# Second perceptron: down-projection blocks spread one behind each product, and ScalarE's order of copies and squares

### What is the reference?

```python
# attention: batch 8, heads 8, sequence 576, head size 64, chunks of 64
x = attn_out.transpose(0, 2, 1, 3).reshape(4608, 512)

def _moe_ref(x, w_in, w_out):          # first perceptron, 512 -> 2048 -> 512
    h = x @ w_in
    r = np.maximum(h, 0.0)
    return (r * r) @ w_out

def _moe2_ref(x, w_in, w_out):         # second perceptron, 512 -> 2048 -> 512
    h = x @ w_in
    beta = 1.0
    neg = h <= -beta
    pos = h >= beta
    g = np.where(pos, h, np.where(neg, 0.0, (h + beta) ** 2 / (4.0 * beta)))
    return (g @ w_out).astype(np.float32)
```

### What was edited?

From the third pair on, one block stands behind every product and two behind the fifth; the first four blocks are those of the second slice of pair n-2, the other four those of the first slice of pair n-1. The run of four blocks after the seventh product is gone; eight blocks a pair remain eight. The first two pairs keep their order of blocks. On ScalarE, from the fourth pair on, `square` of a pair's first slice moves from the end of that pair to behind the first chain copy of the next pair, and `square` of its second slice moves from ahead of the second chain copy to behind it. ScalarE's copy of the third old sum (`copy_acc(t, 2)`) moves ahead of `hidden_in_hi`, and VectorE's copy of the fourth moves ahead of the last `add`. What is computed is the same.

```diff
@@ -75,7 +75,7 @@
 QUARTER_STEPS = {2: 0, 3: 1, 4: 2}
 SUM_STEPS = {5: 0, 6: 1}
 
-EARLIER_BLOCKS = {2: 1, 4: 1, 5: 2}
+BLOCKS_BEHIND = {1: 1, 2: 1, 3: 1, 4: 1, 5: 2, 6: 1, 7: 1}
 BLOCKS_AT_FIRST = ({1: 3, 5: 2, 7: 3}, {5: 3, 7: 1})
 
 
@@ -878,8 +878,8 @@
                     return [(LAST_A, f, 0, j) for f in (FT - 2, FT - 1) for j in range(KT)]
                 if n == 1:
                     return [(TILES, 0, 1, j) for j in range(KT)]
-                before = n - 2
-                return [(TILES + before // SLICE_PAIRS, 2 * (before % SLICE_PAIRS) + 1, 1, j) for j in range(KT)]
+                return [(TILES + before // SLICE_PAIRS, 2 * (before % SLICE_PAIRS) + half, 1, j)
+                        for before, half in ((n - 2, 1), (n - 1, 0)) for j in range(KT)]
 
             def tile_of_pairs(t, par):
                 for i in range(SLICE_PAIRS):
@@ -887,11 +887,8 @@
                     blocks = iter(blocks_between(n))
                     for p in range(NP):
                         product(t, i, par, p)
-                        for _ in range((BLOCKS_AT_FIRST[n] if n < 2 else EARLIER_BLOCKS).get(p + 1, 0)):
+                        for _ in range((BLOCKS_AT_FIRST[n] if n < 2 else BLOCKS_BEHIND).get(p + 1, 0)):
                             down_block(*next(blocks))
-                    if n > 1:
-                        before = n - 1
-                        down(TILES + before // SLICE_PAIRS, 2 * (before % SLICE_PAIRS), 1)
 
             def tile(t, par, phase, attends):
                 after_visit = phase == 0 and past(t, 1)
@@ -1155,18 +1152,16 @@
                     if n == 0:
                         late_weights_in(FT - 1)
                     copy_chain(n, 0, 0)
-                    if n in (1, 2):
+                    if n > 0:
                         square(s - 2)
+                        hidden_in_hi(s - 2)
+                    copy_chain(n, 2, 2)
                     if n > 0:
-                        hidden_in_hi(s - 2)
-                    if n > 1:
                         square(s - 1)
+                    if n == 1:
+                        late_weights_out(FT - 1)
                     if ends:
                         x_sum_in_hi(t, 0)
-                    copy_chain(n, 2, 2)
-                    if n == 1:
-                        square(s - 1)
-                        late_weights_out(FT - 1)
                     if i == 1 and n > 1:
                         copy_acc(t, 0)
                     if i == 0:
@@ -1180,15 +1175,13 @@
                         late_weights_out(FT - 2)
                     if ends:
                         x_sum_in_hi(t, 2)
+                    if i == 1 and n > 1:
+                        copy_acc(t, 2)
                     if n > 0:
                         hidden_in_hi(s - 1)
                     copy_chain(n, 5, 1)
-                    if i == 1 and n > 1:
-                        copy_acc(t, 2)
                     if n == 0:
                         copy_acc(t, 0, 2)
-                    if n > 1:
-                        square(s)
 
             for g in range(2):
                 for which, blocks in ((0, q_blocks), (1, k_blocks)):
@@ -1228,6 +1221,7 @@
             tile(LAST_A, 0, 0, False)
             for t in range(TILES, END):
                 tile_of_pairs(t, t % 2)
+            square(FT * END - 2)
             hidden_in_hi(FT * END - 2)
             square(FT * END - 1)
             hidden_in_hi(FT * END - 1)
@@ -1526,7 +1520,7 @@
                     if ends:
                         x_sum_in_lo(t, 0)
                     add(NP * n + 5, CHAINED * n + 3, 6, 3)
-                    if n == 1:
+                    if i == 1:
                         copy_last_of_acc(t)
                     if ends:
                         x_sum_in_lo(t, 1)
@@ -1535,8 +1529,6 @@
                     if n > 0:
                         hidden_in_lo(s - 1)
                     add(NP * n + 7, CHAINED * n + 3, 6, 2)
-                    if i == 1 and n > 1:
-                        copy_last_of_acc(t)
                     add_parts(n, 0)
                     add_parts(n, 1)
                     clip(s)
```

### What does the profiler show before the change?

One profiled execution on the slowest core, in us unless ns is written; L12 is line 12 of the kernel. 1 busy time (PEld: TensorE's weight loads), 2 busy tenths in 40 slices (PEclk: granted clock), 3 DMA queues, 4 the chain that ended last, 5 costly groups with the idle time before them and its releaser, 6 DMA issues.

```text
span 1595.3 us, 26225 instructions
## 1 busy us (share of the span) xinstructions
PE 1585.0 (99%) x9582; PEld 1323.3 (83%) x9582; DVE 1089.1 (68%) x2044; ACT 764.4 (48%) x1722; POOL 249.8 (16%) x322
## 2 busy tenths in 40 slices
PE   8999999999999999999999999999999999999999
PEld 6888888888888888888887888888888888888887
DVE  5778776666767766664146777777777777777765
ACT  5564444444344444433455454545454545555543
POOL 5644031120404010000342000000000000000000
PEclk9999999999999999999999999999999999999999
DMA  9634132231313221200435353434353433444341
GB/s 193 143 89 119 34 113 53 67 88 42 118 26 108 54 80 34 67 15 8 138 96 182 106 159 106 150 90 156 106 158 106 138 120 117 128 132 132 106 132 54
DMA packets 174508, 162.11 MB, mean 102 GB/s; under 512 B 117280, under 2 KB 123424, under 8 KB 172080
## 3 DMA queue, kind: packets, MB, share of 16 engines
q0 software_dynamic: 44448, 96.54, 20.4%
q1 hardware_dynamic: 127280, 63.26, 14.5%
q10 hardware_dynamic: 2656, 0.66, 0.2%
HBM read 133.17 MB, written 27.26 MB: 101 GB/s over the span
## 4 chain that ended last, share of the span: by engine, by line
PE 98%; DVE 1%; ACT 0%; issue 0%; DMA 0%; SPq 0%; DVEq 0%; ACTq 0%
PE banks L705 25%; PE banks L709 25%; PE banks L635 24%; PE banks L689 14%; PE banks L692 7%; PE banks L805 1%; PE banks L817 1%; DMA shared<-in_k_dram 0%; PE banks L646 0%; DVE prob_sum L1322 0%; PE banks L793 0%; DVE score_max L1296 0%; DVE hidden_raw L1496 0%; ACT hidden_clipped L1141 0%; ACT hidden_in_parts L1136 0%
## 5 line engine op out<-in xcount | busy, mean ns | idle before, releaser
L709 PE MATMUL banks<-w_out_split,hidden_split 128*128 128x512 f32 x1728 | 441.5, 391 | 0.0
L705 PE MATMUL banks<-hidden_split,w_out_split 128*128 128x512 f32 x1728 | 418.1, 391 | 0.0
L635 PE MATMUL banks<-x_t_split,w_in_split 128*128 128x512 f32 x1716 | 409.3, 389 | 0.0
L705 PEld LDWEIGHTS banks<-hidden_split,w_out_split 128*128 128x128 f32 x1728 | 322.5, 188 | 67.7 <-issue 0.3
L635 PEld LDWEIGHTS banks<-x_t_split,w_in_split 128*128 128x128 f32 x1716 | 321.9, 188 | 66.8
L709 PEld LDWEIGHTS banks<-w_out_split,hidden_split 128*128 128x128 f32 x1728 | 303.9, 188 | 48.2
L1063 ACT ACTIVATE banks<-banks 128x512 f32<-128x512 f32 x144 | 84.6, 588 | 375.6 <-PE banks L635 374.4
L1394 DVE TENSOR_TENSOR hidden_split<-banks,hidden_split 128x512 fp32r<-128x512 f32 x144 | 99.6, 692 | 210.6 <-ACT banks L1068 209.6
L1136 ACT COPY hidden_in_parts<-banks 128x512 f32<-128x512 f32 x288 | 169.2, 587 | 140.6 <-PE banks L692 139.5
L689 PE MATMUL banks<-x_t_split,w_in_split 128*128 128x512 f32 x720 | 224.9, 394 | 0.0
L1469 DVE TENSOR_TENSOR hidden_in_parts<-banks,hidden_in_parts 128x512 f32<-128x512 f32 x216 | 149.4, 692 | 81.7 <-ACT hidden_in_parts L1136 56.6
(11 more groups left out here) (101 smaller groups left out, 1347.1 us busy)
## 6 DMA issues: line engine op xcount, KB each, us to landing
w_in_split<-w_in_sums_split POOLq DMA_DIRECT2D x72, 1024.0 KB, 5.5
mlp_out_t<-stage SPq DMA_DIRECT2D x9, 1024.0 KB, 3.9
v_and_probs_t<-mlp_out_t SPq DMA_DIRECT2D x9, 1024.0 KB, 4.8
shared<-in_q_dram SPq DMA_DIRECT2D x68, 128.0 KB, 3.0
shared<-in_k_dram SPq DMA_DIRECT2D x68, 128.0 KB, 3.2
v_and_probs_t<-in_v_dram SPq DMA_DIRECT2D x66, 128.0 KB, 3.2
w_in_sums_split<-stage POOLq DMA_DIRECT2D x16, 512.0 KB, 3.0
out_dram<-stage SPq DMA_DIRECT2D x8, 1024.0 KB, 6.7
```

What stands on the lines that cost most here:

```text
L635: last = nc.tensor.matmul(h_ps[:, bank, :], w_in[:, kt, w, cols], x_t[:, par, x, kt, :], start=(kt == 0 and w == HI and x == HI), stop=(kt ...
L705: last = nc.tensor.matmul(acc[:, j, :], w_out[:, of_w, w, cols], hid[:, half, x, :], start=first, stop=end)
L709: last = nc.tensor.matmul(acc[:, j, :], hid[:, half, w, cols], w_out[:, of_w, x, :], start=first, stop=end)
```

### What were the times without the change?

| | |
|---|---|
| median of 3 runs | 1597.65 us (1597.44 to 1599.02) |
| the profiled execution's own time | 1597.07 us |
| its span in the profile | 1595.3 us |
| TensorE matmul (PE) busy | 1585.0 us, 99% |
| TensorE weight load (PEld) busy | 1323.3 us, 83% |
| VectorE (DVE) busy | 1089.1 us, 68% |
| ScalarE (ACT) busy | 764.4 us, 48% |
| GpSimd (POOL) busy | 249.8 us, 16% |
| chain that ended last | PE 98%, DVE 1% |
| mean granted TensorE clock | 1.000 |

### Did it help?

Run time stayed within half a per cent, up by 0.48%.

The changed kernel took 1605.18 us (median of 6 runs, 1604.65 to 1605.66) where the kernel before took 1597.55 us (6 runs, 1597.22 to 1599.02). The ratio is 1.0048 with a 95% interval of 1.0038 to 1.0058: 7.6 us slower. The forecast was 1599.2 us, with 1602.0 as the upper bound of its range.

The account below looks back on a forecast made before the run. The prediction took TensorE, almost never waiting from 850 us on, as the bound. It added 1.0 us for the tail and 0.6 us for the tiles' second pairs to 1597.65, giving 1599.2 us, 1597.0 to 1602.0 eight times in ten.

Parts of the forecast that it names:

- A block costs 0.69 us and a product about the same, back to back; the change moves blocks, it removes none.: On TensorE, eight blocks and seven products fill a pair's 10.33 us; moving blocks adds no matmul time.
- No wait in an ordinary pair.: What hangs on the seventh product comes 2.07 us later in a pair, but the fifth block still finds its slice ready.
- At a tile's second pair a block waits 0.1 us for VectorE's copy, eight times.: VectorE's old-sum copy ends at about 6.95 us, its block stands at 6.9; some 0.5 to 1 us in all.
- The tail waits 1.0 us.: At the kernel's end, TensorE reaches slice 14's high part at 1586.45 us, but it comes at 1587.48: 1.0 us wait.
- The two waits of before belong to the first pairs, so nothing comes back.: TensorE's two waits from 850 us on, 1.3 us together, probably lie where block order is kept: no gain.
- The strongest way to the other side: Wider chain spacing closes small semaphore gaps between TensorE's matmuls, 0.05 us in each of 70 pairs: 1595.7 us; no separate chance.

### Why was the prediction wrong?

The mechanism that carries the result is missing from the prediction. A product is two matmuls of 512 columns and two of 256, and a block is three of 512. The main cause: from the second 256-column matmul on, six matmuls of TensorE take 33 ns more in all, once for each group of products that stand together without a block between them; the change splits four such groups a pair of slices into seven, and 3 x 33 ns over 70 pairs are 7 of the 7.6 us. It is shown by taking the narrow matmuls away: with the 256-column matmuls widened to 512 columns and everything else kept, the order of before took 1700.41 us and the order of after 1701.60, and a pair 11.787 us in both. It is shown again by the steps between: with one block moved so that six groups are left, a pair took 10.400 us, between 10.333 for four and 10.433 for seven; and with the blocks spread two by two but in four groups, an ordinary pair took 10.333 us.

The steps of the prediction, in short, and what became of each:

- "A block costs 0.69 us and a product about the same, back to back; the change moves blocks, it removes none." This is the step that failed: it takes the rate of TensorE as independent of what stands beside what. The sum had the warning in it. Twelve matmuls in a run took 2.73 us, 0.2275 each; 24 of those and seven products at 0.6825 make 10.24 us, and the pair took 10.33. The prediction took 0.69 us for a block and a product alike, from the tail's 48 matmuls at 0.230 us, and 15 x 0.69 = 10.35 hid the 0.09 us left over. They are most of the 0.13 us that the four groups cost. The tail's mean was higher for another reason: its 11.05 us include the whole recorded 0.39 us of the last matmul; from first start to last start it is (11.05 - 0.39) / 47 = 0.2268 each.
- "No wait in an ordinary pair." Right, and for the reason given. In the changed kernel the first pass over the larger value starts 2.4 us into the pair (2.5 was foreseen), and no distance between matmuls is stretched by a wait.
- "At a tile's second pair a block waits 0.1 us for VectorE's copy, eight times." Mis-sized and small: that pair took 10.457 us against 10.433, 0.024 us more, 0.2 us in all. How close it is was seen when the blocks stood elsewhere: spread two by two behind products 1, 3, 5 and 6, that pair took 0.71 us more than its neighbours.
- "The tail waits 1.0 us." Right in its mechanism, and somewhat small: the list of waits has 0.9 us, but by the starts of the matmuls the tail took 1.3 us more than before.
- "The two waits of before belong to the first pairs, so nothing comes back." Half right: one of them, with the third pair's 11.14 us, was in the part that changed, and that pair fell to 10.43 us, 0.7 us back.
- The strongest way to the other side was said to be small gaps at semaphores that the wider spacing closes, for 1595.7 us. There are no such gaps: the undisturbed matmuls stand at 226.7 ns in both orders, with all semaphores in place.
- What the prediction weighed, the tail, the tiles' second pairs and the old waits, came to about 1.3 + 0.2 - 0.7 = 0.8 us, where its sum had 1.0 + 0.6 = 1.6. The term that it lacked is 7.0 us, and 0.8 + 7.0 is the measured 7.6 within 0.2.
- The new order of copies and squares on ScalarE and VectorE is not to blame, and it is needed. With TensorE's order alone changed the kernel took 1643.6 us: a wait of 0.23 us in each pair at the third product, and 3.1 us more by the starts at each tile's second pair. With ScalarE's and VectorE's order alone changed it took 1609.92 us, by 0.18 us a pair at the seventh product. The change as a whole has neither of these waits.

What stays open is the cause inside TensorE. With the two narrow ones in the middle of a product instead of at its end the time is the same (1597.57 us), but with narrow and wide ones alternating the kernel before took 1602.22 us against 1597.35, so a lone narrow matmul disturbs too, and the cost depends on the order. The length of a weight load alone does not explain it: it takes 188 ns in the records, and behind 448-column matmuls that stand 206 and 211 ns apart the next two wide ones still take 10 ns more. Narrow matmuls also write another stretch of their bank than wide ones, and which of the two matters was not separated. Whether three adjoining products would pay once or twice was not tried.

### What carries over to other kernels?

Where TensorE never waits, the time is the number of matmuls times their distance from start to start, and that distance depends on the neighbours: keep the pieces that hold narrow matmuls side by side, and count the places where a narrow one is followed by wide ones before spreading work between them. A share of 99% busy and an empty list of waits do not show 1% of lost rate; matmuls per 100 us do. When the parts of a sum leave a remainder (0.09 us of 10.33 here), ask what it scales with before multiplying by 70 pairs.

### What did the hardware show that was not expected?

- 512 columns stand 226.7 ns apart and 256 columns 113.3 ns at a granted clock of 1.00, the upper of its two levels, 2.4 GHz: 0.443 ns a column at either width, where one column a clock would be 0.417.
- After two 256-column matmuls the next five of 512 columns take 7, 9, 2, 6 and 4 ns more, 33 ns with the second narrow one. The sum is 27 ns at 384 columns and 47 for four narrow ones in a row. At 448 columns it is 30 if 198.3 ns are reckoned for a narrow one, with only 10 of it behind them. Ordinary pairs of one run agree within a nanosecond.
- A second set of 256-column matmuls two wide ones behind the first starts no new disturbance: 233, 236, s116, s112, 233, 231, then 227 ns (s marks the narrow ones).
- Waits of TensorE under some 0.16 us each (389 - 227 ns) leave no trace in the waits, since a matmul's recorded length covers them. In the kernel with only ScalarE's and VectorE's order changed, 12 us of waits at the seventh product are missing from the list altogether: they are 0.05 and 0.09 us on two neighbouring distances. A longer wait is booked short too: the tail's 1.3 us as 0.9.
